# Top-k attention, two experts' layers: threshold mask and its product merged into one VectorE instruction, negated maximum moved to GpSimd, new issue orders

## The chip, the cores and the metric

One core of one Trainium2 chip runs the whole kernel in one launch. The metric is device time in microseconds, of which several runs are taken. One more run is profiled, and all rows below are of that one execution. Engines are called by the names of the profile: PE (TensorE matmul), PEld (its weight loads), DVE (VectorE), ACT (ScalarE), POOL (GpSimd) and SP (SyncE).

## The reference

Only the attention is touched. The mixture of experts and the last layer that follow it are the same in both kernels.

```python
B, H, S, D = q.shape                      # 4, 8, 576, 64, float32
scores = scale * np.matmul(q, k.transpose(0, 1, 3, 2))
kth = np.partition(scores, -32, axis=-1)[..., -32:-31]
mask = scores >= kth
scores = np.where(mask, scores, -1000000000.0)
scores = scores - np.max(scores, axis=-1, keepdims=True)
attn = np.exp(scores)
attn = attn / (np.sum(attn, axis=-1, keepdims=True) + 1e-09)
return np.matmul(attn, v).astype(np.float32)
```

## The kernel before

The 32 heads are taken as 16 pairs. A pair gives 9 tiles of 128 query rows by 576 scores, four per head and one that holds the last 64 rows of both, so there are 144 tiles (`TILES`). `attend_quick` (L175) treats them one after the other. Five instruction streams, one per engine, are written out by hand and meet at semaphores that count tiles; within an engine instructions start in the written order.

What happens to tile t, in order of the data:

- PE multiplies q by k (`scores`, L437) into PSUM, two tiles at a time (the ninth of a pair alone); ACT copies the scores to SBUF (`save_scores`, L297). There are six `score` buffers.
- DVE finds the 8 largest of each of 8 chunks of 72 scores (L373), and then in three rounds of max and match_replace on these 64 candidates (L378, L384, L392, L402, L407) the largest 24 of the row. A tiny multiplication (L412) makes `edge` from the 24th.
- ACT takes the sign of every score against the edge (`take_sides`, L305), with a row sum `balance`. POOL multiplies score and sign (`rest`, L266), so that the scores under the edge can be ranked by magnitude; DVE takes 8 of them (L389) and picks the exact 32nd largest (`pick`, L395) into `thr`.
- DVE compares the scores with `thr` (L417, TENSOR_SCALAR is_ge, result 0 or 1 in `rests`). Meanwhile ACT negates and scales the row maximum (`negate_max`, L311) and computes the exponentials into `prob` (`exp`, L316, three `prob` buffers). POOL multiplies the two (`mask`, L271).
- PE transposes the masked row block in five pieces (`turn`, L446), ACT copies them to SBUF (`save_turned`, L322), PE multiplies with v and a column of ones (`values`, L455), ACT stores the result (`save_out`, L332, L335, L336).

DVE works in steps: step t holds the last part of tile t (`rest`), the rounds of tile t+2 (`chain`) and the chunk maxima of tile t+3 (`chunks`), interleaved so that a result is never needed by the next instruction. ACT's step t takes the sides of tile t+2, negates t+3, exponentiates t+2, stores t-2, saves scores of t+5 and copies the transposed t. PE's step t is turn t, values t-1, scores t+6. POOL alternates mask t and rest t+2. SP loads q, k and v of the next head pair (L230 to L238). After the attention, `check_quick` looks at whether the quick method held, and stage B and stage C follow.

Of the kernel before, what the change touches and what calls it, by code (L numbers as in the profile page):

```python
# [174 lines left out]
def attend_quick(nc, q_t, k_t, v, bank, ident, x_all, g):  # L175
# [4 lines left out]
    WRAP = 2 * NT  # L180
    with ExitStack() as ctx:
# [37 lines left out]
        masked = sem("masked")  # L219
# [38 lines left out]
        @block.gpsimd  # L258
        def _(pool):
            def rest(t, s):  # L260
# [5 lines left out]
                pool.tensor_tensor(rests[:, s % 2, :], score[:, s % SB, :], side[:, s % 2, :], ALU.mult).then_inc(rested, 1)  # L266

            def mask(t, s):

                wait_all(pool, (kept, t + 1), (exped, t + 1))  # L270
                pool.tensor_tensor(prob[:, s % PB, 0:S], prob[:, s % PB, 0:S], rests[:, s % 2, :], ALU.mult).then_inc(masked, 1)  # L271
# [12 lines left out]
            pool.wait_ge(const_set, g["N_CONST"])  # L284
            rest(0, 0)
            rest(1, 1)
            for t in range(TILES):
                mask(t, t % WRAP)
                if t + 2 < TILES:
                    rest(t + 2, (t + 2) % WRAP)  # L290

        @block.scalar
        def _(act):
            def save_scores(t, s):
                act.wait_ge(scored, t + 1)
                at_least(act, kept, t - SB + 1)
                act.activation(score[:, s % SB, :].rearrange("p (b s) -> p b s", b=2),  # L297
                               score_ps[s % 2][:, :, 0:HALF], ACT.Copy).then_inc(saved, 1)

            def take_sides(t, s):  # L300
# [4 lines left out]
                act.activation(side[:, s % 2, :], score[:, s % SB, :], ACT.Sign, bias=g["edge"][:, t:t + 1],  # L305
                               scale=-EDGE_SCALE, accum_out=balance[:, s % PB:s % PB + 1]).then_inc(sided, 1)

            def negate_max(t, s):

                act.wait_ge(max_found, t + 1)  # L310
                act.activation(neg_max[:, s % SB:s % SB + 1], top[:, s % SB, 0:1], ACT.Copy, scale=-SCALE).then_inc(max_ready, 1)  # L311

            def exp(t, s):
                act.wait_ge(max_ready, t + 1)
                at_least(act, turned, t - PB + 1)
                act.activation(prob[:, s % PB, 0:S], score[:, s % SB, :], ACT.Exp,  # L316
                               bias=neg_max[:, s % SB:s % SB + 1], scale=SCALE).then_inc(exped, 1)

            def save_turned(t, s):
                act.wait_ge(turned, t + 1)  # L320
                at_least(act, summed, t - 1)
                act.activation(prob_t[:, s % 2, :, :].rearrange("p c q -> p (c q)"), turned_ps[:, 0:QW],  # L322
                               ACT.Copy).then_inc(turned_sb, 1)

            def save_out(t, s):
                act.wait_ge(summed, t + 1)
                i, j = divmod(t, NT)
                o = out_ps[s % 2]
# [10 lines left out]
            for t in range(4):  # L339
                save_scores(t, t)  # L340
            for t in range(2):
                negate_max(t, t)
                exp(t, t)
            take_sides(0, 0)
            save_scores(4, 4)
            take_sides(1, 1)
            negate_max(2, 2)
            for t in range(TILES):
                if t + 2 < TILES:
                    take_sides(t + 2, (t + 2) % WRAP)  # L350
                if t + 3 < TILES:
                    negate_max(t + 3, (t + 3) % WRAP)
                if t + 2 < TILES:
                    exp(t + 2, (t + 2) % WRAP)
                if t >= 2:
                    save_out(t - 2, (t - 2) % WRAP)
                if t + 5 < TILES:
                    save_scores(t + 5, (t + 5) % WRAP)
                save_turned(t, t % WRAP)
            for t in range(TILES - 2, TILES):  # L360
                save_out(t, t % WRAP)

        @block.vector
        def _(dve):
            def step(t, s, rest, chain, chunks):

                c, sc = t + 2, (s + 2) % WRAP
                a, sa = t + 3, (s + 3) % WRAP
                jc, buf = sc % SB, cand[:, sc % 2, :]

                def candidates(*chunks):
                    for n in chunks:
                        ins = dve.max(cand[:, sa % 2, 8 * n:8 * n + 8], score[:, sa % SB, n * CW:(n + 1) * CW])  # L373
                    return ins
# [10 lines left out]
                if chunks:  # L385
                    candidates(1, 2)
                if rest:
                    wait_all(dve, (rested, t + 1))
                    dve.max(top[:, s % SB, SURE:TOPK], rests[:, s % 2, :]).then_inc(rest_found, 1)  # L389
# [3 lines left out]
                if rest:  # L393
                    wait_all(dve, (rest_found, t + 1), (sided, t + 1))
                    dve.scalar_tensor_tensor(out=pick[:, :], in0=g["counts"][:, :], scalar=balance[:, s % PB:s % PB + 1],  # L395
                                             in1=top[:, s % SB, SURE - 1:TOPK], op0=ALU.is_equal, op1=ALU.mult,
                                             accum_out=g["thr"][:, t:t + 1]).then_inc(picked, 1)
                if chunks:
                    candidates(3)
# [3 lines left out]
                if chunks:  # L403
                    candidates(4, 5)
# [3 lines left out]
                if chunks:  # L408
                    candidates(6)
                if chain:  # L410
                    wait_all(dve, (sure_found, c + 1))
                    dve.tensor_scalar(g["edge"][:, c:c + 1], top[:, jc, SURE - 1:SURE], EDGE, None, ALU.mult).then_inc(edge_ready, 1)  # L412
                if chunks:
                    candidates(7).then_inc(cand_done, 1)
                if rest:
                    wait_all(dve, (picked, t + 1))
                    dve.tensor_scalar(rests[:, s % 2, :], score[:, s % SB, :], g["thr"][:, t:t + 1], None, ALU.is_ge).then_inc(kept, 1)  # L417

            dve.wait_ge(const_set, g["N_CONST"])
            for t in range(-3, TILES):  # L420
                step(t, t % WRAP, rest=t >= 0, chain=0 <= t + 2 < TILES, chunks=t + 3 < TILES)
# [3 lines left out]
        def _(pe):  # L425
            def scores(unit):
# [4 lines left out]
                for half in range(2):  # L431
                    for t in unit:
                        s = t % WRAP
                        par, j = divmod(s, NT)
                        c, h = divmod(j, 2)
                        rows = slice(h * DH, (h + 1) * DH) if c < FULL else slice(0, P)
                        ins = pe.matmul(score_ps[s % 2][:, half, 0:HALF], q_sb[par][rows, c * P:(c + 1) * P],  # L437
                                        k_sb[par][rows, half * HALF:(half + 1) * HALF], start=True, stop=True)
# [3 lines left out]
            def turn(t, s):  # L442
                pe.wait_ge(masked, t + 1)
                at_least(pe, turned_sb, t)
                for c in range(KC):
                    ins = pe.transpose(turned_ps[:, c * P:(c + 1) * P], prob[:, s % PB, c * P:(c + 1) * P], ident[:, :])  # L446
                ins.then_inc(turned, 1)

            def values(t, s):
# [3 lines left out]
                for c in range(KC):  # L453
                    k = P if c < FULL else TAIL
                    ins = pe.matmul(out_ps[s % 2], prob_t[0:k, s % 2, c, :], v_sb[s // NT][0:k, c, :],  # L455
# [6 lines left out]
            for t in range(0, 6, 2):  # L462
                scores(first_of[t])
            for t in range(TILES):
# [1136 lines left out]
```

## Time and profile before

| | |
|---|---|
| median of 3 runs | 1136.62 us (1136.6 to 1136.92) |
| profiled execution, first to last instruction (span) | 1135.6 us |
| mean granted PE clock | 0.967 of full |
| busy: PE, DVE, ACT, POOL | 923.3, 782.8, 566.9, 520.3 us |

The profiled execution has no device time of its own beside its span; the runs' median is 1.0 us above the span. Durations of single instructions overlap their neighbours a little on the engine, so the pace of an engine is read from start to start. Averages over the span mix stages: the attention lasts to about 532 us, where DVE is nearly always busy; after about 615 us PE is.

### The profile page before, as it was taken

What the parts mean: (1) busy time and instruction counts of PE and PEld (TensorE: products, weight loads), DVE (VectorE), ACT (ScalarE), POOL (GpSimd) and SP (SyncE); (2) the same over time, 40 slices, a digit from 0 to 9 for tenths busy, and PEclk for the clock granted to TensorE, in tenths of its full rate; (3) what the DMA queues carried; (4) which work ended last, traced back from release to release, by engine and by line L of the source; (5) the groups of instructions that cost most, each with busy time, mean ns of one, the idle gap of its engine ahead of it and who ended that gap; (6) DMA issues with size and microseconds to landing.
All of it is one profiled execution on the core that took longest, in us unless ns stands there. A gap on an engine that the chain in (4) does not pass through costs nothing. (4 is left out here: it accounts for less than half of the span.)

```text
span 1135.6 us, 21100 instructions
## 1 busy us (share of the span) xinstructions
PE 923.3 (81%) x6187; PEld 784.4 (69%) x6187; DVE 782.8 (69%) x3404; ACT 566.9 (50%) x1298; POOL 520.3 (46%) x452
## 2 busy tenths in 40 slices
PE   5777777777777777775846899999999999999985
PEld 3656565655656565654536789898888989888874
DVE  6999999999999999995973352443525344352523
ACT  5888888888888888884312221212212122331211
POOL 4777777777777777775532011111111111441101
PEclk9999999999999999999875899999999999999997
DMA  2001111101011111000813001000010002200000
GB/s 67 29 29 33 33 34 34 33 12 34 23 33 34 33 34 34 12 1 3 314 55 133 8 13 38 10 28 18 18 31 15 28 18 92 92 18 25 13 10 8
DMA packets 38187, 43.56 MB, mean 38 GB/s; under 512 B 24785, under 2 KB 24785, under 8 KB 38098
## 3 DMA queue, kind: packets, MB, share of 16 engines
q1 hardware_dynamic: 34738, 32.06, 8.9%
q0 software_dynamic: 3360, 10.49, 2.8%
q8 instruction: 35, 0.57, 0.2%
q14 instruction: 54, 0.44, 0.1%
HBM read 70.84 MB, written 9.96 MB: 71 GB/s over the span
## 5 line engine op out<-in xcount | busy, mean ns | idle before, releaser
L373 DVE MAX8 cand<-score 128x8 f32<-128x72 f32 x1152 | 227.9, 223 | 8.1 <-ACT score L297 8.1
L266 POOL TENSOR_TENSOR rests<-score,side 128x576 f32<-128x576 f32 x144 | 203.3, 1412 | 62.2 <-DVE pick L395 51.1
L271 POOL TENSOR_TENSOR prob<-prob,rests 128x576 f32<-128x576 f32 x144 | 202.3, 1405 | 56.7 <-DVE rests L417 56.7
L446 PE MATMUL bank<-ident,prob 128*128 128x128 f32 x720 | 111.3, 286 | 137.1 <-POOL prob L271 137.1
L455 PE MATMUL bank<-v_sb,prob_t 128*128 128x129 f32 (+1 forms) x1440 | 213.1, 285 | 0.0
L446 PEld LDWEIGHTS bank<-ident,prob 128*128 128x128 f32 x720 | 76.9, 142 | 185.9 <-POOL prob L271 185.9
L455 PEld LDWEIGHTS bank<-v_sb,prob_t 128*128 128x128 f32 (+1 forms) x1440 | 183.2, 190 | 17.6 <-issue 0.2
L322 ACT ACTIVATE prob_t<-bank 128x640 f32<-128x640 f32 x144 | 101.6, 705 | 86.2 <-PE bank L446 86.1
L417 DVE TENSOR_SCALAR rests<-score,bounds 128x576 f32<-128x576 f32 x144 | 130.6, 907 | 0.1
L437 PE MATMUL bank<-k_sb,q_sb 64*128 64x288 f32 (+1 forms) x576 | 115.6, 434 | 7.7 <-DMA k_sb<-k_t 6.3
L305 ACT ACTIVATE side<-score,bounds 128x576 f32<-128x576 f32 x144 | 110.7, 769 | 2.2 <-DVE bounds L412 2.2
L316 ACT ACTIVATE prob<-score,neg_max 128x576 f32<-128x576 f32 x144 | 109.7, 762 | 0.1
L389 DVE MAX8 top<-rests 128x8 f32<-128x576 f32 x144 | 107.0, 743 | 3.2 <-POOL rests L266 3.2
L1246 POOL TENSOR_SCALAR stat<-stat 128x1 f32<-128x1 f32 x20 | 4.5, 227 | 213.1 <-DVE stat L1401 213.0
L297 ACT ACTIVATE score<-bank 128x576 f32<-128x576 f32 x144 | 93.0, 647 | 9.6 <-PE bank L437 7.6
L1478 PE MATMUL bank<-h_t_hi,w_hi 128*128 128x256 f32 x320 | 90.4, 282 | 4.6 <-DVE w_lo L1453 4.6
L1478 PE MATMUL bank<-x_t_hi,w_hi 128*128 128x256 f32 x320 | 91.5, 286 | 1.4 <-DVE x_t_lo L1360 1.4
L1304 ACT ACTIVATE e<-bank,stat 128x1024 f32<-128x1024 f32 x20 | 24.2, 1209 | 136.7 <-DVE stat L1386 136.7
L1478 PE MATMUL bank<-x_t_hi,w_lo 128*128 128x256 f32 x320 | 90.6, 283 | 0.0
L1478 PE MATMUL bank<-x_t_lo,w_hi 128*128 128x256 f32 x320 | 90.5, 283 | 0.0
L1478 PE MATMUL bank<-h_t_hi,w_lo 128*128 128x256 f32 x320 | 90.4, 282 | 0.0
L1478 PE MATMUL bank<-h_t_lo,w_hi 128*128 128x256 f32 x320 | 90.1, 282 | 0.0
(179 smaller groups left out, 1982.7 us busy)
## 6 DMA issues: line engine op xcount, KB each, us to landing
raw<-w SPq DMA_DIRECT2D x22, 2048.0 KB
q_sb<-q_t SPq DMA_DIRECT2D x16, 320.0 KB, 2.9
k_sb<-k_t SPq DMA_DIRECT2D x16, 288.0 KB, 3.3
v_sb<-v SPq DMA_DIRECT2D x32, 128.0 KB, 2.3
x_rows<-x_n SPq DMA_DIRECT2D x16, 256.0 KB
win_sb<-w_in SPq DMA_DIRECT2D x1, 2048.0 KB, 9.2
wout_sb<-w_out SPq DMA_DIRECT2D x1, 2048.0 KB, 14.5
v_sb<-v SPq DMA_DIRECT2D x32, 16.0 KB, 2.2
```

Of the source, the lines that this page charges most:

```text
L266: pool.tensor_tensor(rests[:, s % 2, :], score[:, s % SB, :], side[:, s % 2, :], ALU.mult).then_inc(rested, 1)
L271: pool.tensor_tensor(prob[:, s % PB, 0:S], prob[:, s % PB, 0:S], rests[:, s % 2, :], ALU.mult).then_inc(masked, 1)
L305: act.activation(side[:, s % 2, :], score[:, s % SB, :], ACT.Sign, bias=g["edge"][:, t:t + 1], scale=-EDGE_SCALE, accum_out=balance[:, s % ...
L316: act.activation(prob[:, s % PB, 0:S], score[:, s % SB, :], ACT.Exp, bias=neg_max[:, s % SB:s % SB + 1], scale=SCALE).then_inc(exped, 1)
L322: act.activation(prob_t[:, s % 2, :, :].rearrange("p c q -> p (c q)"), turned_ps[:, 0:QW], ACT.Copy).then_inc(turned_sb, 1)
L373: ins = dve.max(cand[:, sa % 2, 8 * n:8 * n + 8], score[:, sa % SB, n * CW:(n + 1) * CW])
L389: dve.max(top[:, s % SB, SURE:TOPK], rests[:, s % 2, :]).then_inc(rest_found, 1)
L417: dve.tensor_scalar(rests[:, s % 2, :], score[:, s % SB, :], g["thr"][:, t:t + 1], None, ALU.is_ge).then_inc(kept, 1)
L437: ins = pe.matmul(score_ps[s % 2][:, half, 0:HALF], q_sb[par][rows, c * P:(c + 1) * P], k_sb[par][rows, half * HALF:(half + 1) * HALF], st ...
L446: ins = pe.transpose(turned_ps[:, c * P:(c + 1) * P], prob[:, s % PB, c * P:(c + 1) * P], ident[:, :])
L455: ins = pe.matmul(out_ps[s % 2], prob_t[0:k, s % 2, c, :], v_sb[s // NT][0:k, c, :], start=(c == 0), stop=(c == KC - 1))
L1478: ins = pe.matmul(dst, lhs[a][:, c, l_at], rhs[b][:, c, r_at], start=(c == 0 and n == 0), stop=(c == chunks - 1 and n == len(parts) - 1))
```

## The change

The keep mask and its product with the exponentials become one DVE scalar_tensor_tensor: (score is_ge thr) mult prob, written in place to `prob`. POOL's `mask` and its semaphore `masked` are gone, and `rests` now only holds POOL's `rest`. The merged instruction waits for `exped` as well as `picked`; PE's `turn` waits for `kept`. `negate_max` moves from ACT to POOL. ACT, DVE, PE and POOL issue in new orders. PE runs the scores 8 tiles ahead in place of 6, and the values 2 tiles behind in place of 1. Buffer numbers are now taken from t itself, which names the same buffers.

```diff
@@ gpsimd
-                at_least(pool, masked, t - 1)
-                at_least(pool, picked, t)
+                at_least(pool, rest_found, t - 1)
                 pool.tensor_tensor(rests[...], score[...], side[...], ALU.mult).then_inc(rested, 1)
-            def mask(t, s):
-                wait_all(pool, (kept, t + 1), (exped, t + 1))
-                pool.tensor_tensor(prob[...], prob[...], rests[...], ALU.mult).then_inc(masked, 1)
+            def negate_max(t):
+                pool.wait_ge(max_found, t + 1)
+                at_least(pool, exped, t - SB + 1)
+                pool.tensor_scalar(neg_max[:, t % SB:t % SB + 1], top[:, t % SB, 0:1], -SCALE, 0.0, ALU.mult,
+                                   ALU.add).then_inc(max_ready, 1)
...
-            rest(0, 0)
-            rest(1, 1)
-            for t in range(TILES):
-                mask(t, t % WRAP)
-                if t + 2 < TILES:
-                    rest(t + 2, (t + 2) % WRAP)
+            for t in range(-2, TILES):
+                if 0 <= t + 1 < TILES:
+                    rest(t + 1)
+                if t + 2 < TILES:
+                    negate_max(t + 2)
@@ scalar (the old order is L339 to L361)
-            def negate_max(t, s):
-                act.wait_ge(max_found, t + 1)
-                act.activation(neg_max[...], top[...], ACT.Copy, scale=-SCALE).then_inc(max_ready, 1)
+            for t in range(-6, TILES + 4):
+                if there(t + 6):
+                    save_scores(t + 6)
+                if there(t + 1):
+                    exp(t + 1)
+                if there(t - 4):
+                    save_out(t - 4)
+                if there(t - 2):
+                    save_turned(t - 2)
+                if there(t + 3):
+                    take_sides(t + 3)
@@ vector, one step; c = t + 2, a = t + 3 (the old order is L376 to L417)
                 if chain:
                     dve.max(top[:, jc, 0:8], buf).then_inc(max_found, 1)
-                    candidates(0)
+                    candidates(0, 1)
                     dve.match_replace(buf, top[:, jc, 0:8], buf, NEG).then_inc(left_two, 1)
-                    candidates(1, 2)
-                    dve.max(top[:, s % SB, SURE:TOPK], rests[:, s % 2, :]).then_inc(rest_found, 1)
+                    candidates(2, 3)
                     dve.max(top[:, jc, 8:16], buf).then_inc(second_found, 1)
-                    dve.scalar_tensor_tensor(out=pick[:, :], ...).then_inc(picked, 1)
-                    candidates(3)
+                    candidates(4, 5)
                     dve.match_replace(buf, top[:, jc, 8:16], buf, NEG).then_inc(left_three, 1)
-                    candidates(4, 5)
+                    dve.max(top[:, t % SB, SURE:TOPK], rests[:, t % 2, :]).then_inc(rest_found, 1)
                     dve.max(top[:, jc, 16:SURE], buf).then_inc(sure_found, 1)
                     candidates(6)
+                    dve.scalar_tensor_tensor(out=pick[:, :], ...).then_inc(picked, 1)
                     dve.tensor_scalar(g["edge"][:, c:c + 1], ...).then_inc(edge_ready, 1)
                     candidates(7).then_inc(cand_done, 1)
-                    wait_all(dve, (picked, t + 1))
-                    dve.tensor_scalar(rests[:, s % 2, :], score[:, s % SB, :], g["thr"][:, t:t + 1], None, ALU.is_ge).then_inc(kept, 1)
+                    wait_all(dve, (picked, t + 1), (exped, t + 1))
+                    dve.scalar_tensor_tensor(out=prob[:, t % PB, 0:S], in0=score[:, t % SB, :], scalar=g["thr"][:, t:t + 1],
+                                             in1=prob[:, t % PB, 0:S], op0=ALU.is_ge, op1=ALU.mult).then_inc(kept, 1)
@@ tensor
-                pe.wait_ge(masked, t + 1)
+                pe.wait_ge(kept, t + 1)
...
-            for t in range(0, 6, 2):
-                scores(first_of[t])
-            for t in range(TILES):
-                turn(t, t % WRAP)
-                if t >= 1:
-                    values(t - 1, (t - 1) % WRAP)
-                if t + 6 in first_of:
-                    scores(first_of[t + 6])
-            values(TILES - 1, (TILES - 1) % WRAP)
+            for t in range(-8, TILES + 2):
+                if t >= 2:
+                    values(t - 2)
+                if 0 <= t < TILES:
+                    turn(t)
+                if t + 8 in first_of:
+                    scores(first_of[t + 8])
```

## Rows read from the trace of the kernel before

**Rows 1.** Busy time by stage: stretch, its length, each engine's busy us (instructions), clock, DMA.
```profile
20.00:560.00 540.00, 396.95 (x2822) 318.63 (x2823) 526.03 (x2862) 427.33 (x1018) 410.43 (x309) 0.99 0.12 38
620.00:1136.00 516.00, 484.48 (x3091) 433.23 (x3090) 207.76 (x419) 116.74 (x241) 79.46 (x118) 0.98 0.08 27
```

**Rows 2.** Timeline, one DVE step: start, us, engine line op tiles [idle before <-releaser].
```profile
299.77 0.91 DVE L417 TENSOR_SCALAR rests<-score,bounds 128x576 f32<-128x576 f32 x1
300.60 0.21 DVE L378 MAX8 top<-cand 128x8 f32<-128x64 f32 x1
...
301.33 0.74 DVE L389 MAX8 top<-rests 128x8 f32<-128x576 f32 x1
...
301.99 0.21 DVE L392 MAX8 top<-cand 128x8 f32<-128x64 f32 x1
302.12 0.22 DVE L395 SCALAR_TENSOR_TENSOR pick<-counts,balance,top 128x9 f32<-128x9 f32 x1
302.26 0.08 DVE L395 DVE_READ_ACCUMULATOR pick<-counts,balance,top 128x1 f32 x1
...
302.52 1.42 POOL L266 TENSOR_TENSOR rests<-score,side 128x576 f32<-128x576 f32 x1 [0.36 <-DVE pick L395]
...
303.33 0.92 DVE L417 TENSOR_SCALAR rests<-score,bounds 128x576 f32<-128x576 f32 x1
```

**Rows 3.** L417 alone, all 144: min/median/max ns.
```profile
L417 DVE TENSOR_SCALAR rests<-score,bounds x144: 519/909/1325, 18.3 to 526.2; 128x576 f32<-128x576 f32 x144
```

**Rows 4.** Timeline of the attention's end, DVE against POOL.
```profile
519.72 1.41 POOL L266 TENSOR_TENSOR rests<-score,side 128x576 f32<-128x576 f32 x1 [0.20 <-DVE pick L395]
520.11 1.32 DVE L417 TENSOR_SCALAR rests<-score,bounds 128x576 f32<-128x576 f32 x1
521.52 1.40 POOL L271 TENSOR_TENSOR prob<-prob,rests 128x576 f32<-128x576 f32 x1 [0.39 <-DVE rests L417]
522.14 0.80 DVE L395 SCALAR_TENSOR_TENSOR pick<-counts,balance,top 128x9 f32<-128x9 f32 x1
```

**Rows 5.** DVE groups by shape after the attention: line op tiles xcount | busy us, mean ns.
```profile
L1004 DVE TENSOR_TENSOR x_all<-tile_of,slot_no 128x612 f32<-128x612 f32 x1 | 0.8, 796 | 0.0
L941 DVE SCALAR_TENSOR_TENSOR mod_b<-mod_f,bias_sb 128x144 f32<-128x144 f32 x1 | 0.3, 308 | 0.0
```

**Rows 6.** Timeline, ACT and PE in the same step.
```profile
300.06 0.77 ACT L305 ACTIVATE side<-score,bounds 128x576 f32<-128x576 f32 x1
300.85 0.20 ACT L311 ACTIVATE neg_max<-top 128x1 f32<-128x1 f32 x1
300.96 0.76 ACT L316 ACTIVATE prob<-score,neg_max 128x576 f32<-128x576 f32 x1
301.63 0.20 ACT L332 ACTIVATE x_all<-bank 128x65 f32<-128x65 f32 x1
301.73 0.64 ACT L297 ACTIVATE score<-bank 128x576 f32<-128x576 f32 x1
302.22 0.76 PE L446 MATMUL bank<-ident,prob 128*128 128x128 f32 x5 [1.49 <-POOL prob L271]
303.02 0.71 ACT L322 ACTIVATE prob_t<-bank 128x640 f32<-128x640 f32 x1 [0.65 <-PE bank L446]
304.13 1.13 PE L437 MATMUL bank<-k_sb,q_sb 64*128 64x288 f32 x7
```

**Rows 7.** Timeline of the start.
```profile
12.27 2.29 PE L437 MATMUL bank<-k_sb,q_sb 64*128 64x288 f32 x8 [1.34 <-ACT score L297]
13.84 0.76 ACT L305 ACTIVATE side<-score,bounds 128x576 f32<-128x576 f32 x1
14.84 1.40 POOL L266 TENSOR_TENSOR rests<-score,side 128x576 f32<-128x576 f32 x1 [11.11 <-ACT side L305]
16.28 0.76 DVE L389 MAX8 top<-rests 128x8 f32<-128x576 f32 x1 [1.92 <-POOL rests L266]
18.30 0.88 DVE L417 TENSOR_SCALAR rests<-score,bounds 128x576 f32<-128x576 f32 x1
20.71 1.33 PE L446 MATMUL bank<-ident,prob 128*128 128x128 f32 x5 [6.15 <-POOL prob L271]
27.84 0.77 PE L446 MATMUL bank<-ident,prob 128*128 128x128 f32 x5 [0.15 <-POOL prob L271]
```

**Rows 8.** Timeline of the last DVE steps and what is left behind them.
```profile
517.13 0.91 DVE L417 TENSOR_SCALAR rests<-score,bounds 128x576 f32<-128x576 f32 x1
520.04 0.15 DVE L412 TENSOR_SCALAR bounds<-top 128x1 f32<-128x1 f32 x1
528.75 2.89 PEld L455 LDWEIGHTS bank<-v_sb,prob_t 128*128 128x128 f32 x20
532.10 0.22 ACT L336 ACTIVATE x_all<-bank 64x65 f32<-64x65 f32 x1
```

**Rows 9.** The page's costliest groups: POOL's small operation that is nearest to the moved one.
```profile
L1246 POOL TENSOR_SCALAR stat<-stat 128x1 f32<-128x1 f32 x20 | 4.5, 227 | 213.1 <-DVE stat L1401 213.0
```

More of the change, by code:

```diff
@@ L284, in _, with save_scores, take_sides @@
             pool.wait_ge(const_set, g["N_CONST"])
-            rest(0, 0)
-            rest(1, 1)
-            for t in range(TILES):
-                mask(t, t % WRAP)
+            for t in range(-2, TILES):
+                if 0 <= t + 1 < TILES:
+                    rest(t + 1)
                 if t + 2 < TILES:
-                    rest(t + 2, (t + 2) % WRAP)
+                    negate_max(t + 2)
         @block.scalar
         def _(act):
-            def save_scores(t, s):
+            def save_scores(t):
                 act.wait_ge(scored, t + 1)
                 at_least(act, kept, t - SB + 1)
-                act.activation(score[:, s % SB, :].rearrange("p (b s) -> p b s", b=2),
-                               score_ps[s % 2][:, :, 0:HALF], ACT.Copy).then_inc(saved, 1)
-            def take_sides(t, s):
+                act.activation(score[:, t % SB, :].rearrange("p (b s) -> p b s", b=2),
+                               score_ps[t % 2][:, :, 0:HALF], ACT.Copy).then_inc(saved, 1)
+            def take_sides(t):
                 act.wait_ge(edge_ready, t + 1)
@@ L304, in take_sides, with exp, save_turned, save_out @@
                 at_least(act, picked, t - PB + 1)
[L305 to L313 removed]
+                act.activation(side[:, t % 2, :], score[:, t % SB, :], ACT.Sign, bias=g["edge"][:, t:t + 1],
+                               scale=-EDGE_SCALE, accum_out=balance[:, t % PB:t % PB + 1]).then_inc(sided, 1)
+            def exp(t):
                 act.wait_ge(max_ready, t + 1)
                 at_least(act, turned, t - PB + 1)
[L316 to L319 removed]
+                act.activation(prob[:, t % PB, 0:S], score[:, t % SB, :], ACT.Exp,
+                               bias=neg_max[:, t % SB:t % SB + 1], scale=SCALE).then_inc(exped, 1)
+            def save_turned(t):
                 act.wait_ge(turned, t + 1)
                 at_least(act, summed, t - 1)
[L322 removed]
+                act.activation(prob_t[:, t % 2, :, :].rearrange("p c q -> p (c q)"), turned_ps[:, 0:QW],
                                ACT.Copy).then_inc(turned_sb, 1)
[L325 removed]
+            def save_out(t):
                 act.wait_ge(summed, t + 1)
                 i, j = divmod(t, NT)
[L328 removed]
+                o = out_ps[t % 2]
                 if j < 2 * FULL:
@@ L337, in save_out, with there, step @@
                                    ACT.Copy).then_inc(out_saved, 1)
[L339 to L347, printed above, removed]
-            for t in range(TILES):
-                if t + 2 < TILES:
[L350 to L361, printed above, removed]
+            def there(t):
+                return 0 <= t < TILES
+            for t in range(-6, TILES + 4):
[9 more added lines that the diff above has]
+                    take_sides(t + 3)
         @block.vector
         def _(dve):
[L365 to L369, printed above, removed]
+            def step(t, rest, chain, chunks):
+                c, a = t + 2, t + 3
+                jc, buf = c % SB, cand[:, c % 2, :]
                 def candidates(*chunks):
                     for n in chunks:
-                        ins = dve.max(cand[:, sa % 2, 8 * n:8 * n + 8], score[:, sa % SB, n * CW:(n + 1) * CW])
+                        ins = dve.max(cand[:, a % 2, 8 * n:8 * n + 8], score[:, a % SB, n * CW:(n + 1) * CW])
                     return ins
@@ L392, in step @@
                     dve.max(top[:, jc, 8:16], buf).then_inc(second_found, 1)
[L393 to L397, printed above, removed]
                 if chunks:
-                    candidates(3)
+                    candidates(4, 5)
                 if chain:
@@ L402, in step @@
                     dve.match_replace(buf, top[:, jc, 8:16], buf, NEG).then_inc(left_three, 1)
-                if chunks:
-                    candidates(4, 5)
+                if rest:
+                    wait_all(dve, (rested, t + 1))
+                    dve.max(top[:, t % SB, SURE:TOPK], rests[:, t % 2, :]).then_inc(rest_found, 1)
                 if chain:
@@ L409, in step @@
                     candidates(6)
+                if rest:
+                    wait_all(dve, (rest_found, t + 1), (sided, t + 1))
+                    dve.scalar_tensor_tensor(out=pick[:, :], in0=g["counts"][:, :], scalar=balance[:, t % PB:t % PB + 1],
+                                             in1=top[:, t % SB, SURE - 1:TOPK], op0=ALU.is_equal, op1=ALU.mult,
+                                             accum_out=g["thr"][:, t:t + 1]).then_inc(picked, 1)
                 if chain:
```

27 lines of the change are left out of this document (10 added, 17 removed).

## The prediction

> **What bounds the kernel now.** I read the table by stages first. From 20 to 560 us DVE is busy 526 of 540 us, and the other 14 lie mostly behind the last tile; PE has 397, ACT 427, POOL 410 [rows 1]. After 620 us PE is busy 94% and the change touches nothing there. So the question is what one DVE step costs, and whether anything else can become late. L417 starts at 18.30 for tile 0 and at 517.13 for tile 140 [rows 7, 8]: (517.13 - 18.30) / 140 = 3.563 us per tile, and no row of DVE inside shows idle time.
>
> Then I read one step by starts [rows 2]. L417 holds DVE from 299.77 to 300.60, 0.83 us. But busy is not the same as working. The median of L417 is 0.909 and its minimum 0.519 [rows 3]; the reader should ask what it does in the 0.39 between. At 303.33 it starts while POOL's L266 (302.52 for 1.42) runs to 303.94, and ends at 304.25, 0.31 after POOL. At the end of the stage again: it starts at 520.11, POOL ends at 521.13, and it ends at 521.43, again 0.30 later [rows 4]. L417 is held until POOL is done. The same happens to an instruction with two SBUF tensors: pick (L395), 0.22 us in the step, took 0.80 at 522.14 and ended at 522.94 with POOL's L271 (522.92) [rows 2, 4]. So VectorE waits for a POOL multiply inside instructions that count as busy.
>
> **DVE, the path.** The merged instruction replaces L417. No row shows it at 576 elements. Its nearest rows are a two-tensor operation of 612 elements, 796 ns, and a scalar_tensor_tensor of 144, 308 ns [rows 5]. The slope is (796 - 308) / 468 = 1.043 ns per element, so 576 take 308 + 432 x 1.043 = 758 ns. Consecutive DVE instructions overlap by 0.08 (L389: 0.74 long, the next starts after 0.66; L417: 0.91 and 0.83) [rows 2], so it should hold DVE for 0.68. Bounds: 0.66, the slot of the equally long L389, and 0.76, no overlap. Gain per step 0.83 - 0.68 = 0.15, bounds 0.07 to 0.17. With more digits (3.563 per step, of which the rest without L417 is 2.73) the new period is 3.41. The same instructions otherwise fill the step, and their new places keep a producer at least one instruction from its consumer. The closest is pick to the merged instruction: pick's accumulator is out 0.22 after its start (302.12 to 302.34), and edge and the last chunk, some 0.34 of starts, lie between.
>
> Here a rule speaks against the change. The Trainium skill (VectorE: DVE Perf Modes, "The perf-mode tier table") says that a float32 tensor_scalar in SBUF runs at two elements per cycle and an operation on two tensors at one. By that alone 0.52 becomes 0.76, and 144 x 0.24 = 35 us would be lost; the 0.519 minimum agrees with it, the 0.909 median is what the kernel pays.
>
> **Does POOL still hold DVE?** That decides the sum, so I lay out the phase of a steady step, with 0 at the step's first instruction and the period 3.41, from the slots of DVE (0.13 for a small max or match, 0.66 for L389, 0.15 for pick, 0.06 for edge). L389 starts at 1.45, pick at 2.37, edge at 2.52, the merged instruction at 2.73, until 3.48. Edge is ready at 2.66 and releases take_sides on ACT: 0.77, and its accumulator to 0.86 more or less from the start at 2.70 to 2.85, so the sides are there at 3.6 to 3.75, which is 0.2 to 0.35 of the next step. POOL's rest, 1.41, then runs from about 0.35 to 1.76, and negate_max (0.23 by the nearest POOL row [rows 9]) to 2.05. POOL is idle when pick and the merged instruction come. The margin is 0.3 for pick and 1.0 for the merged instruction. Rest itself is needed by L389 one step later, at 1.45 of the step after: 3 us of cover. If that cover were gone DVE would wait for it, as at 16.28 [rows 7].
>
> The Trainium skill (SBUF — State Buffer, "Who interferes with whom") says that a DVE instruction with two SBUF inputs and a GpSimd instruction that reads SBUF exclude each other for a whole instruction. The 0.80 of pick [rows 4] agrees, and by it the place of POOL's multiply is all that separates the forecast from the slower case below.
>
> **The added waits.** The merged instruction also waits for exp. Behind it on DVE stands everything, so this wait is dangerous. ACT's work per step by starts [rows 6]: sides 0.79 (300.06 to 300.85), exp 0.67, store 0.10, scores 0.58 (0.64 less overlap), turned copy 0.62: 2.76 of 3.41; before it was 0.11 more with negate_max, which now costs POOL 0.23, in place of the 1.41 of the mask. In ACT's order: sides end at 0.15 to 0.3 of the step, scores to 0.9, exp to 1.6, store to 1.7, turned copy to 2.3, idle to 2.7. But scores come from PE. turn waits for ACT's copy of the tile before (one PSUM buffer), so it starts at about 2.3; five transposes hold PE for 0.6, then a pair of scores takes 1.44 (303.82 to 305.26; the last seven of eight are 304.13 for 1.13) [rows 6], so they are there at 4.35, that is 0.94 of the next step. Then save_scores ends at 1.6, exp at 2.3, against 2.73 where DVE wants it: margin 0.4 in 64 such steps (four pairs in nine tiles), more in the others. The turned copy then ends at 2.95, sides start 0.2 late, and POOL's rest and negate_max end near 2.2: still before pick at 2.37. PE's load is 0.6 + 1.4 for turn and values and 0.7 for scores, 2.7 of 3.41. save_scores also waits for the tile whose `score` buffer it takes, kept at 0.07 of the step, before its place. SP's loads are asked for a whole head pair, about 30 us, ahead; their order on SP does not change. I cost all of these at nothing, hidden under DVE.
>
> **Start.** Before, take_sides of tile 0 stands behind two exps and starts at 13.84, POOL's rest at 14.84, and DVE waits 1.92 [rows 7]. In the new order it stands behind the fourth save_scores only, at about 12.1, rest ends at 14.5, and L389 comes at its place at 15.0. Then the second score pair (12.27 for 2.29), a save, sides, another save and exp of tile 0 follow on ACT, done at 16.85; the first merged instruction starts at 16.9 to 17.1 (POOL's second rest ends at 17.15) against 18.30. Gain 1.2. PE is at the slow pace until 27.8 (five transposes 1.33, later 0.77 [rows 7]). In the new order its first turns come later and farther apart, so slow blocks meet the ring above: some steps pay a few tenths. I take 0.7, bounds 0 to 3.
>
> **End.** Before, the last edge is at 520.19 and the last store at 532.32: 12.1 [rows 8]. After, one POOL multiply of 1.40 is gone from the way, but four tiles, not three, are still with PE and ACT, since the turned copy lags. From the edge: exp of 143 is done at 4.1, the cycles of turn (0.77), copy (0.70) and values (about 1.45 each, 20 loads in 2.89 [rows 8]) on PE then end at 12.9. Loss 0.8, bounds -1 to 2.
>
> **Sum.** 141 steps up to the last edge: 141 x 0.153 = 21.6 less; start 1.2 less, slow blocks 0.7 more, end 0.8 more: 21.3 less. Against the profile's span 1135.6 that is 1114.3. The runs' median is 1.0 above, so 1115.3.
>
> **Rivals.**
> 1. The ring wins a part: exp comes after 2.73 in the steps with a pair of scores. For it: a margin of only 0.4 out of modelled ends of matmuls. Against: before, ACT waits for PE too, up to 0.65 [rows 6], and DVE never. Price: 0.25 late in 64 steps gives 16 back, 1131.
> 2. The wait takes the place of the wait removed (slower). Mechanism: POOL's multiply is running when the merged instruction comes, and it pays, as L417 did, 0.39 on top: 0.68 + 0.39 = 1.07 against 0.83, +0.24 x 144 = 35, so 1171. It decides from 0.15 of mean wait per step. It needs rest to start at 1.3 of the step or later, in place of 0.35, so sides one us later than laid out. For it: pick and L417 both show the hold [rows 3, 4], and the new instruction is the longest candidate yet. Against: edge alone starts sides, and that ties POOL to DVE.
> 3. PE keeps the slow pace of the start for longer. A ring with 1.33 for the turn and 2.29 for the scores is 1.5 longer, 1.1 beyond the margin: 64 x 1.1 - 21 = +49, 1186. Granted clock 0.99 over the stage [rows 1] and a PE load hardly changed speak against it.
> 4. It does nothing: the instruction takes no overlap (0.76) and the rivals' small waits eat the remaining 0.07 per step, 1136.
>
> **How the numbers follow.** Forecast, 1110 to 1127 with all bounds (144 x 0.17 = 24.5 and 1 at the start give 1111, nearly 1110; 0.07 per step gives 1127): chance 0.80. Rival 1: 0.08. Rival 4: 0.03. Rival 2: 0.06. Rival 3: 0.03. Faster by over 0.2% (2.3 us, about what a measurement can tell here): forecast and most of rival 1, 0.87; within: 0.04; slower: 0.09. The range is that of the forecast, a little wider above, 1110 to 1128, and leaves out 0.2.
>
> **What would show it.** Right: period between merged instructions 3.41, its duration 0.75 to 0.77 with a minimum equal to the median, no DVE idle before it; POOL's L266 starting about 0.35 into a step and over before pick. Wrong: durations of it above 0.9 that end with a POOL row (rival 2); idle before it put down to exp, every second step (rival 1), with PE blocks at 1.33 (rival 3). It would be wrong as a whole if something after 532 us moved, where I change nothing.

## Result and the profile after

The changed kernel takes 1125.7 us in the median (1125.15 to 1127.11) against 1136.61 before: ratio 0.9907, interval 0.9893 to 0.9921 (the ratios here are those of the measurement, which differ by a few hundredths of a per cent from the quotient of two medians). That is 10.9 us less, inside the predicted range, but only half of the 21.3 that the sum gave. The profiled execution, whose own run took 1125.15, has a span of 1123.4.

The page and the table by stages of the kernel after, as in [rows 1]:

```profile
span 1123.4 us, 21093 instructions
L262 POOL TENSOR_TENSOR rests<-score,side 128x576 f32<-128x576 f32 x144 | 202.8, 1408 | 275.6 <-ACT side L302 275.6
L397 DVE SCALAR_TENSOR_TENSOR prob<-score,bounds,prob 128x576 f32<-128x576 f32 x144 | 116.0, 805 | 3.6 <-ACT prob L308 1.5
```
```profile
20.00:540.00 520.00, 401.90 (x2744) 315.02 (x2743) 501.68 (x2834) 400.62 (x870) 229.10 (x306) 0.98 0.11 32
```

POOL has lost its 202 us of mask, and its rest now waits for the sides only. L397 on its own, where [rows 3] had 519/909/1325:

```profile
L397 DVE SCALAR_TENSOR_TENSOR prob<-score,bounds,prob x144: 793/803/820, 17.7 to 513.0; 128x576 f32<-128x576 f32 x144
```

Minimum, median and maximum are within 4%: it is never held by POOL. But it is 45 ns longer than the 758 of the sum. A steady step in the timeline, as in [rows 2]:

```profile
300.45 0.81 DVE L397 SCALAR_TENSOR_TENSOR prob<-score,bounds,prob 128x576 f32<-128x576 f32 x1
...
301.17 0.23 DVE L360 MAX8 top<-cand 128x8 f32<-128x64 f32 x1
...
301.38 1.41 POOL L262 TENSOR_TENSOR rests<-score,side 128x576 f32<-128x576 f32 x1 [1.49 <-ACT side L302]
...
302.62 0.75 DVE L379 MAX8 top<-rests 128x8 f32<-128x576 f32 x1
302.76 0.19 POOL L268 TENSOR_SCALAR neg_max<-top 128x1 f32<-128x1 f32 x1
...
303.55 0.22 DVE L387 SCALAR_TENSOR_TENSOR pick<-counts,balance,top 128x9 f32<-128x9 f32 x1
...
303.90 0.80 DVE L397 SCALAR_TENSOR_TENSOR prob<-score,bounds,prob 128x576 f32<-128x576 f32 x1
```

The reader should see three things. L397 holds DVE for 0.72 (300.45 to 301.17), not 0.68. POOL starts 0.21 into the step, where the laid-out phase had 0.35, and is idle when pick and L397 come. The step is 303.90 - 300.45 = 3.45; most are 3.44. L379, a maximum with one SBUF input, runs its first 0.17 us beside POOL's multiply and still takes 0.75: not every VectorE instruction is held.

Not all of them. The starts of L397 for tiles 20 to 29 are 87.84, 91.28, 94.84, 98.30, 101.97, 105.43, 108.87, 112.32, 115.75, 119.19; their differences:

```
3.44  3.56  3.46  3.67  3.46  3.44  3.45  3.43  3.44
```

This repeats every nine tiles, 31.35 to 31.37 us in place of 9 x 3.44 = 30.96, and at the start one step of 4.47 stands out. The window of the 3.67, with what comes late:

```profile
97.76 0.71 ACT L314 ACTIVATE prob_t<-bank 128x640 f32<-128x640 f32 x1
98.62 0.74 PE L426 MATMUL bank<-ident,prob 128*128 128x128 f32 x5 [0.62 <-ACT prob_t L314]
99.28 1.24 PE L417 MATMUL bank<-k_sb,q_sb 64*128 64x288 f32 x8
100.55 0.65 ACT L294 ACTIVATE score<-bank 128x576 f32<-128x576 f32 x1 [1.33 <-PE bank L417]
101.10 0.77 ACT L308 ACTIVATE prob<-score,neg_max 128x576 f32<-128x576 f32 x1
101.87 0.71 ACT L314 ACTIVATE prob_t<-bank 128x640 f32<-128x640 f32 x1
101.97 0.82 DVE L397 SCALAR_TENSOR_TENSOR prob<-score,bounds,prob 128x576 f32<-128x576 f32 x1
```

The chain of rival 1, link by link: turned copy, transposes, scores, save, exp (done at 101.87), and L397 at 101.97, 0.23 later than its place. The next turned copy stands behind that exp on ACT (101.87), and the next transposes wait for it, so the chain closes on itself; it is called the ring below. The start, where [rows 7] had DVE waiting at 16.28:

```profile
16.10 1.45 DVE L387 SCALAR_TENSOR_TENSOR pick<-counts,balance,top 128x9 f32<-128x9 f32 x1
16.11 1.43 POOL L262 TENSOR_TENSOR rests<-score,side 128x576 f32<-128x576 f32 x1 [1.52 <-ACT side L302]
...
17.70 0.80 DVE L397 SCALAR_TENSOR_TENSOR prob<-score,bounds,prob 128x576 f32<-128x576 f32 x1
...
32.49 0.82 DVE L397 SCALAR_TENSOR_TENSOR prob<-score,bounds,prob 128x576 f32<-128x576 f32 x1 [0.95 <-ACT prob L308]
```

And the end, as in [rows 8]:

```profile
508.58 0.15 DVE L392 TENSOR_SCALAR bounds<-top 128x1 f32<-128x1 f32 x1
...
521.44 0.22 ACT L328 ACTIVATE x_all<-bank 64x65 f32<-64x65 f32 x1
```

The balance of the attention: the first L397 starts 0.60 earlier than L417 did (17.70, 18.30). From there to the end of the last edge (508.73, before 520.19) it is 491.03 in place of 501.89, 10.86 less. From the edge to the last store it is 12.93 in place of 12.13. So 0.60 + 10.86 - 0.80 = 10.66 us less at the last store (521.66, 532.32), close to the 10.9 of the medians. The span of this execution is 12.2 shorter. The other 1.5 lie mostly in the last stage, which the change doesn't touch: PE's first two blocks of products on the chain took 13.27 and 12.93 us, before 14.21 and 13.44, at a mean granted clock of 0.86 and 0.88, before 0.79 and 0.85. One more term of the comparison: in each run of the changed kernel the device time is 1.7 to 1.8 us above the span, where the sum added 1.0. An estimate from that: the profiled execution of the kernel before took some 1137.3, 0.7 above the median.

### The profile page after: what moved, and what is told of

It reads as the page before. It is cut to its first block and busy times, and to the rows that moved or that the text cites. A ratio compares the mean times of both kernels' runs of the same rounds, so it can differ in the third digit from the quotient of the medians.

```text
span 1123.4 us, 21093 instructions
## 1 busy us (share of the span) xinstructions
PE 938.6 (84%) x6187; PEld 787.4 (70%) x6187; DVE 770.4 (69%) x3404; ACT 543.9 (48%) x1154; POOL 340.3 (30%) x452
## 5 line engine op out<-in xcount | busy, mean ns | idle before, releaser
L355 DVE MAX8 cand<-score 128x8 f32<-128x72 f32 x1152 | 217.6, 221 | 8.1 <-ACT score L294 8.1
L435 PE MATMUL bank<-v_sb,prob_t 128*128 128x129 f32 (+1 forms) x1440 | 218.6, 289 | 0.0
L426 PE MATMUL bank<-ident,prob 128*128 128x128 f32 x720 | 107.3, 280 | 106.7 <-ACT prob_t L314 106.7
L397 DVE SCALAR_TENSOR_TENSOR prob<-score,bounds,prob 128x576 f32<-128x576 f32 x144 | 116.0, 805 | 3.6 <-ACT prob L308 1.5
L417 PE MATMUL bank<-k_sb,q_sb 64*128 64x288 f32 (+1 forms) x576 | 103.5, 448 | 9.8 <-DMA k_sb<-k_t 5.1
L379 DVE MAX8 top<-rests 128x8 f32<-128x576 f32 x144 | 108.3, 752 | 0.0
L314 ACT ACTIVATE prob_t<-bank 128x640 f32<-128x640 f32 x144 | 102.3, 710 | 2.1 <-PE bank L426 1.7
L1338 DVE TENSOR_TENSOR y_t_lo<-bank,y_t_hi 128x256 fp32r<-128x256 f32 x40 | 17.0, 425 | 96.4 <-ACT y_t_hi L1263 96.4
L417 PEld LDWEIGHTS bank<-k_sb,q_sb 64*128 64x128 f32 (+1 forms) x576 | 58.4, 197 | 31.2 <-issue 20.2
```

The costliest lines, as they stand in the source:

```text
L314: act.activation(prob_t[:, t % 2, :, :].rearrange("p c q -> p (c q)"), turned_ps[:, 0:QW], ACT.Copy).then_inc(turned_sb, 1)
L355: ins = dve.max(cand[:, a % 2, 8 * n:8 * n + 8], score[:, a % SB, n * CW:(n + 1) * CW])
L379: dve.max(top[:, t % SB, SURE:TOPK], rests[:, t % 2, :]).then_inc(rest_found, 1)
L397: dve.scalar_tensor_tensor(out=prob[:, t % PB, 0:S], in0=score[:, t % SB, :], scalar=g["thr"][:, t:t + 1], in1=prob[:, t % PB, 0:S], op0=A ...
L417: ins = pe.matmul(score_ps[t % 2][:, half, 0:HALF], q_sb[i % 2][rows, c * P:(c + 1) * P], k_sb[i % 2][rows, half * HALF:(half + 1) * HALF] ...
L435: ins = pe.matmul(out_ps[t % 2], prob_t[0:k, t % 2, c, :], v_sb[t // NT % 2][0:k, c, :], start=(c == 0), stop=(c == KC - 1))
```

## Experiments

Two questions were open: why the step is 3.44 and not 3.41, and what lengthens the steps. A third was whether merging or the orders bring the gain. Medians of before beside these runs were 1136.65 to 1137.09.

**Is it writing over its own input?**

```diff
-                    dve.scalar_tensor_tensor(out=prob[:, t % PB, 0:S], ...
+                    dve.scalar_tensor_tensor(out=kept_prob[:, t % PB, 0:S], ...
```

> The changed kernel, but the merged instruction writes into a buffer of its own (kept_prob) in place of writing over the exponentials it reads; PE transposes from there. The merged instruction took 803 ns in the median against 758 forecast. Theory A (the extra 45 ns come from writing over its own input): 758 ns, step 3.44 to 3.40 us, about 4.6 to 6 us less, 1120 to 1121. Theory B (they belong to the operation itself, a comparison with a per-row scalar and a product on two SBUF tensors of this length): 803 ns again, 1125.7.

1126.43 us (ratio to before 0.9908, 0.9893 to 0.9923), the same as the changed kernel. The instruction is as long as before:

```profile
L398 DVE SCALAR_TENSOR_TENSOR kept_prob<-score,bounds,prob x144: 790/804/820, 17.7 to 512.9; 128x576 f32<-128x576 f32 x144
```

Theory A falls. The steps of 3.67 and 3.56 are there too.

**Scores ahead of the transposes.**

```diff
             for t in range(-8, TILES + 2):
                 if t >= 2:
                     values(t - 2)
+                if t + 8 in first_of:
+                    scores(first_of[t + 8])
                 if 0 <= t < TILES:
                     turn(t)
-                if t + 8 in first_of:
-                    scores(first_of[t + 8])
```

> The changed kernel, but PE issues the scores of t+8 ahead of the transposes of t. Theory ring (transposes wait for ACT's copy, scores stand behind them, the save and exp of ACT behind those, and the merged instruction behind exp): the steps of 3.67 and 3.57 us that come once each in nine tiles, and the single step of 4.47 at the start, go back to 3.44, 6 us less: 1119.7. Rival (these steps are long for POOL's hold on a two-tensor instruction): no change, 1125.7, since sides are not started earlier than edge allows.

1119.35 us (0.9849, 0.9835 to 0.9862), 6.3 below the changed kernel. Every step up to tile 140 is 3.43 to 3.45, the 4.47 at the start is gone, and L397 waits for nobody: the first tile starts at 17.60, the last at 506.49 in place of 512.98. The ring cost 6.3 us.

**The merged instruction alone, in the old orders.**

```diff
-                    wait_all(dve, (picked, t + 1))
-                    dve.tensor_scalar(rests[:, s % 2, :], score[:, s % SB, :], g["thr"][:, t:t + 1], None, ALU.is_ge).then_inc(kept, 1)
+                    wait_all(dve, (picked, t + 1), (exped, t + 1))
+                    dve.scalar_tensor_tensor(out=prob[:, s % PB, 0:S], in0=score[:, s % SB, :], scalar=g["thr"][:, t:t + 1],
+                                             in1=prob[:, s % PB, 0:S], op0=ALU.is_ge, op1=ALU.mult).then_inc(kept, 1)
```

> The kernel before with the merged instruction alone: POOL's mask is gone, all orders and the place of the negated maximum as before, and POOL's rest still waits for pick. Theory hold (a two-tensor DVE instruction waits until a running POOL multiply is over): rest starts 0.4 us after pick starts and runs 1.41, the merged instruction comes 1.2 after pick, so it lasts 0.8 + 0.6, step 3.56 - 0.83 + 0.72 + 0.6 = 4.05 us, about 1206. Rival (no hold on this instruction, the new orders are not needed for the gain): step 3.44, 1119.

1177.63 us (1.0363, 1.0347 to 1.0378): 41 us slower than before. The timeline shows the hold that rival 2 described:

```profile
302.93 1.40 POOL L265 TENSOR_TENSOR rests<-score,side 128x576 f32<-128x576 f32 x1 [2.46 <-DVE pick L388]
...
303.74 1.20 DVE L410 SCALAR_TENSOR_TENSOR prob<-score,bounds,prob 128x576 f32<-128x576 f32 x1
```

It starts at 303.74, POOL is done at 304.33, it ends at 304.94, 0.61 after. The step is 3.86, not the 4.05 expected: the hold from its start is 0.59, but the first 0.2 us of the instruction pass under it, so that it costs 0.4. L417 in [rows 2] shows the same: 0.52 alone, done 0.31 after POOL.

**POOL's rest moved onto pick.**

```diff
-                at_least(pool, rest_found, t - 1)
+                at_least(pool, rest_found, t)
```

> The changed kernel, but POOL's rest also waits until DVE's maximum over the rest of the tile before (L379) is found, so that it starts about 0.1 us before pick. Nothing needs it earlier. Theory hold: pick waits for the whole multiply, 1.2 to 1.4 us per step, step 4.6 to 4.8 us, about 1300. Rival (no hold): 1125.7.

1287.25 us (1.1324, 1.1303 to 1.1345). Nothing needs the result earlier; only the moment of POOL's multiply has changed.

```profile
303.04 1.41 POOL L262 TENSOR_TENSOR rests<-score,side 128x576 f32<-128x576 f32 x1 [3.07 <-DVE top L379]
303.08 1.40 DVE L387 SCALAR_TENSOR_TENSOR pick<-counts,balance,top 128x9 f32<-128x9 f32 x1
```
```profile
L387 DVE SCALAR_TENSOR_TENSOR pick<-counts,balance,top x144: 222/1395/1447, 15.9 to 674.0; 128x9 f32<-128x9 f32 x144
```

A nine-element instruction takes 1.40 us and ends with POOL. The step is 4.63, 1.19 more.

**Each operation alone.** Seven instructions on DVE behind the last tile, three times each, every one with a wait behind it.

```diff
+                alone(dve.tensor_tensor(o, a, b, ALU.mult))
+                alone(dve.scalar_tensor_tensor(out=o, in0=a, scalar=th, in1=b, op0=ALU.mult, op1=ALU.mult))
+                alone(dve.scalar_tensor_tensor(out=o, in0=a, scalar=th, in1=b, op0=ALU.is_ge, op1=ALU.mult))
+                alone(dve.scalar_tensor_tensor(out=o, in0=a, scalar=0.5, in1=b, op0=ALU.is_ge, op1=ALU.mult))
...
+                alone(dve.tensor_scalar(o, a, th, None, ALU.is_ge))
```

> Scores first on PE, and behind the last tile DVE runs seven extra instructions three times, each alone with a wait behind it, on buffers nobody else uses any more (results unused; the run's time isn't to be compared). Theory per element: the two-tensor product of 576 elements takes 758 ns and every scalar_tensor_tensor of 576 some 790 to 805, while 144 elements take 308, so the extra grows with length; the steeper rate would then have been invisible in the 144-element row. Rival (the extra comes from company: ACT reading the same score buffer at that moment): all of them 758 alone. The comparison (tensor_scalar) is 519 by either.

What the diff leaves out is the third again, with 288 and with 144 elements. The answers per line, in the order of issue:

```profile
L412 DVE TENSOR_TENSOR rests<-score,rests x3: 757/759/759, 507.5 to 517.1; 128x576 f32<-128x576 f32 x3
```
```profile
L413 DVE SCALAR_TENSOR_TENSOR rests<-score,bounds,rests x3: 819/819/820, 508.3 to 517.9; 128x576 f32<-128x576 f32 x3
```
```profile
L414 DVE SCALAR_TENSOR_TENSOR rests<-score,bounds,rests x3: 819/819/820, 509.2 to 518.8; 128x576 f32<-128x576 f32 x3
```
```profile
L415 DVE SCALAR_TENSOR_TENSOR rests<-score,rests x3: 757/758/759, 510.0 to 519.6; 128x576 f32<-128x576 f32 x3
```
```profile
L416 DVE SCALAR_TENSOR_TENSOR rests<-score,bounds,rests x3: 517/518/519, 510.8 to 520.4; 128x288 f32<-128x288 f32 x3
```
```profile
L417 DVE SCALAR_TENSOR_TENSOR rests<-score,bounds,rests x3: 369/369/369, 511.4 to 521.0; 128x144 f32<-128x144 f32 x3
```
```profile
L418 DVE TENSOR_SCALAR rests<-score,bounds x3: 520/520/520, 511.8 to 521.4; 128x576 f32<-128x576 f32 x3
```

Neither theory was right. With an immediate scalar (a constant in the instruction) the operation takes 758, to the nanosecond what the sum had. With a per-row scalar read from SBUF (`bounds` among the inputs) it takes 61 more, at 576 elements and at 144 alike (369 against the 308 of [rows 5], whose inputs name no tensor for the scalar). At the three lengths measured it is a fixed price of the scalar's source, not one per element (576 and 288 elements differ by 301 ns, 1.05 per element). Neither company nor the comparison has a part in it.

How much of the 61 is paid in the step can't be read from 803 - 758. The durations of all DVE rows of the steps shift together from one execution to the next: L397's median is 803 in the changed kernel, 789 with scores first and 832 in this run, and the maximum of 576 elements (L379) goes with it, 753, 740 and 782 in the mean. From start to start nothing moves: L397 holds DVE for 0.72 and L379 for 0.67 in all three. So the merged instruction holds DVE 0.05 longer than L379 does, and 0.04 longer than the 0.68 of the sum.

**The negated maximum back on ACT**, in the changed kernel, ahead of exp.

```diff
@@ gpsimd
-                if t + 2 < TILES:
-                    negate_max(t + 2)
@@ scalar
+                act.activation(neg_max[:, t % SB:t % SB + 1], top[:, t % SB, 0:1], ACT.Copy, scale=-SCALE).then_inc(max_ready, 1)
...
+                if there(t + 2):
+                    negate_max(t + 2)
```

> The changed kernel with the negated maximum back on ACT (ahead of exp), POOL left with its rest alone. Theory ring: ACT's 0.11 us stand in the ring only, so the plain steps stay at 3.44 and the two long steps in nine grow by about 0.1 each, 3 to 4 us more than 1125.7, 1129. Rival (ACT's load is free outside of the ring and the long steps have another cause): 1125.7.

1138.36 us (1.0013, 1.0004 to 1.0022), 12.7 above the changed kernel and three to four times what was expected: the whole gain of the change is gone. So I took the ring apart. The starts of ACT's turned copy (L314, here L310), from one to the next over nine tiles:

```
changed kernel      3.94  4.46  2.66  4.11  2.65  4.12  2.65  4.13  2.65   sum 31.37
negated max on ACT  4.02  4.56  2.75  4.20  2.73  4.22  2.73  4.22  2.73   sum 32.16
```

The first sum is DVE's pace over nine tiles, above its own 30.96. Where scores are in the way a round takes 3.9 to 4.5, without them 2.65, ACT's own work. Both expectations took it that a long round is made good by the next step. It isn't: the rounds add up, and ACT's 0.09 is paid in each of nine: 0.79 per nine tiles, 12.6 over 16 head pairs, which is the 12.7.

**The same, with scores first.**

```diff
@@ scalar
+                if there(t + 2):
+                    negate_max(t + 2)
@@ tensor
+                if t + 8 in first_of:
+                    scores(first_of[t + 8])
                 if 0 <= t < TILES:
                     turn(t)
```

> Scores first on PE, and the negated maximum back on ACT. Moving it back cost 12.7 us where scores stood behind the transposes. Theory ring (that cost is 0.11 us in each of nine consecutive waits of one chain, and scores first takes the chain apart): ACT is busy some 2.9 of 3.44 us, so it costs nothing here, 1119 to 1121. Rival (the 12.7 are the price of the operation on ACT whatever PE does): 1132.

1119.59 us (0.9852, 0.9839 to 0.9866), 0.2 from the kernel with scores first. The same 0.2 us operation costs 12.7 or nothing, by what PE issues first.

**The orders alone**, with the mask in two steps.

```diff
+                    dve.tensor_scalar(keeps[:, t % 2, :], score[:, t % SB, :], g["thr"][:, t:t + 1], None, ALU.is_ge).then_inc(kept, 1)
...
+                pool.tensor_tensor(prob[:, t % PB, 0:S], prob[:, t % PB, 0:S], keeps[:, t % 2, :], ALU.mult).then_inc(masked, 1)
```

> The changed kernel's orders and the negated maximum on POOL, but the mask made in two steps again: DVE compares (tensor_scalar, into a buffer of its own, waiting for exp as the merged instruction did), POOL multiplies behind rest and the negated maximum. Theory hold: POOL now runs two multiplies in a row from the step's start, 0.1 to 2.9 us, so pick at 2.4 waits about 0.5 and the comparison then takes its 0.52, step 3.44 - 0.72 + 0.44 + 0.5 = 3.67, about 1150. Rival (the orders bring the gain and merging adds nothing): about 1125 or less.

1132.4 us (0.9963, 0.995 to 0.9976).

```profile
301.56 0.74 DVE L387 MAX8 top<-rests 128x8 f32<-128x576 f32 x1
301.64 1.40 POOL L264 TENSOR_TENSOR rests<-score,side 128x576 f32<-128x576 f32 x1
...
302.49 0.58 DVE L395 SCALAR_TENSOR_TENSOR pick<-counts,balance,top 128x9 f32<-128x9 f32 x1
...
303.21 0.49 DVE L406 TENSOR_SCALAR keeps<-score,bounds 128x576 f32<-128x576 f32 x1
```

POOL's second multiply is over at 303.04, 2.9 into the step, as laid out. Pick, at 302.49, lasts 0.36 more than its 0.22, not the 0.5 expected, again because 0.2 pass under the hold; the comparison runs free in 0.49. The maximum at 301.56 runs beside POOL's multiply nearly from end to end and takes its usual 0.74: it is not held. The step is 3.52.

**The edge on POOL**, on top of scores first.

```diff
-                    dve.tensor_scalar(g["edge"][:, c:c + 1], top[:, jc, SURE - 1:SURE], EDGE, None, ALU.mult).then_inc(edge_ready, 1)
+                pool.wait_ge(sure_found, t + 1)
+                pool.tensor_scalar(g["edge"][:, t:t + 1], top[:, t % SB, SURE - 1:SURE], EDGE, 0.0, ALU.mult,
+                                   ALU.add).then_inc(edge_ready, 1)
```

> Scores first on PE, and the tiny multiplication that makes the edge moves from DVE to POOL, behind the negated maximum of the same tile. Theory (DVE's slots alone set the step): its 0.06 us slot is saved in each step, 3.44 to 3.38, 8 us below the kernel with scores first, 1111. Rival (POOL's small operation delays pick by its hold, 0.2, or sides come later and ACT's ring binds again): step 3.44 to 3.6, 1119 to 1140.

1114.27 us (0.981, 0.9797 to 0.9824), 5.1 below scores first where 8 were expected. The first step is 3.64, the next 58 are 3.37 to 3.41, most of them the expected 3.38. Then comes one of 3.71, and from there every step is 3.39 to 3.42, up to tile 140. The mean is 3.40. The two halves look different on POOL:

```profile
98.65 0.81 DVE L400 SCALAR_TENSOR_TENSOR prob<-score,bounds,prob 128x576 f32<-128x576 f32 x1
98.87 0.64 POOL L266 TENSOR_SCALAR bounds<-top 128x1 f32<-128x1 f32 x1
```
```profile
302.16 0.23 DVE L393 SCALAR_TENSOR_TENSOR pick<-counts,balance,top 128x9 f32<-128x9 f32 x1
302.19 0.19 POOL L266 TENSOR_SCALAR bounds<-top 128x1 f32<-128x1 f32 x1 [0.55 <-DVE top L388]
302.47 0.79 DVE L400 SCALAR_TENSOR_TENSOR prob<-score,bounds,prob 128x576 f32<-128x576 f32 x1
```

In the first half the edge, 0.19 us of work, takes 0.64 and ends 0.05 after the merged instruction: here VectorE holds POOL, so the hold works both ways. In the second half POOL's tiny instruction comes during pick, and pick holds DVE for 0.162 from start to start in place of 0.137, which is the difference of the steps; why it does was not tested. The turn between them: from 215 to 217 us PE ran at a granted clock of 0.50 (1.2 GHz), after 1.70 us idle (until 214.41), the scores and the exp behind them came late, and L400 waited 0.23 for exp. This version is 1.9% faster than the kernel before, and 11.4 us below the changed one.

## Why the prediction was half right

**What bounds the kernel: right.** The pace is DVE's step, and L417's length was a wait for POOL. The hold appeared in three experiments, at the place laid out for it each time.

**The merged instruction: the mechanism right, the size wrong.** The step "576 take 758 ns, slot 0.68" took its 144-element row from an instruction with an immediate scalar. The per-row scalar adds 61 ns alone and made the slot 0.72. With scores first, where L397 waits for nobody, the step is 3.441 and not 3.41: 0.122 gained per step, not 0.153, or 4.4 us less over 141 steps. The upper bound of the slot, 0.76, held it.

**Does POOL still hold DVE: not in the steady steps, as forecast, but with less room.** Rest starts at 0.2 to 1.1 of the step, never within reach of L397. In one step in nine it reaches pick, where the margin was to be 0.3:

```profile
96.64 1.41 POOL L262 TENSOR_TENSOR rests<-score,side 128x576 f32<-128x576 f32 x1 [2.87 <-ACT side L302]
...
97.96 0.21 DVE L387 SCALAR_TENSOR_TENSOR pick<-counts,balance,top 128x9 f32<-128x9 f32 x1
```

POOL is done 0.09 after pick has started, and pick is no longer for it. The rule of the Trainium skill (SBUF — State Buffer, "Who interferes with whom") is borne out by the 1.40 of pick and the 1.20 of the merged instruction. In the runs about 0.2 us of the held instruction pass under the hold, so that one of 0.59 cost 0.4. The rule on elements per cycle (the Trainium skill, VectorE: DVE Perf Modes, "The perf-mode tier table") agrees in its direction with 520 against 758 alone, though the comparison was measured at one length, which doesn't show its rate. What decided was the hold and not the rate, as forecast.

**The added wait: this step failed.** "Hidden under DVE, margin 0.4 in 64 such steps" looked at one step and let the next begin on time. Two things were missed. A block of scores for a single tile, four instructions of 128 rows, takes nearly as long as a pair's eight of 64 rows, where the prediction had "more in the others" as its margin. And it is followed one step later by the block of a pair, so two long rounds come in a row. The kernel after:

```profile
300.97 1.24 PE L417 MATMUL bank<-k_sb,q_sb 64*128 64x288 f32 x8
...
307.65 1.14 PE L417 MATMUL bank<-k_sb,q_sb 128*128 128x288 f32 x4
...
311.65 1.24 PE L417 MATMUL bank<-k_sb,q_sb 64*128 64x288 f32 x8
```

The two rounds are the 3.94 and 4.46 of the table above, 8.40 in place of 6.88. The others come as 4.12 and 2.65 in turn, 6.77 for two steps, so that there too the ring has only 0.05 a step to spare and not 0.4. An estimate from the table: with 2.65 in place of the 3.94 nine rounds would take 30.1, less than DVE's 30.96.

Rival 1 was named with the right links, at 0.08 and 16 us; it is true in 2 of 9 steps and costs 6.3 (the second experiment), of which the sum had 0.7 for the start. That is 5.6 us of the shortfall.

**Start and end.** The start gained 0.60, not 1.2: I had L397 wait for POOL's second rest, but pick came to it first, at 16.10, was held until 17.55, and L397 stands behind it. The end, from the last edge to the last store, lost the 0.80 of the sum.

**The sum of the misses:** 4.4 for the slot, 5.6 for the ring and 0.6 for the start are 10.6, against 21.3 - 10.7 at the last store, also 10.6. That the total still lies in the range is partly luck: its upper end stood for a slot of 0.76 and no waits, and the room that the slot left, the ring filled. The prediction also said that something moving behind 532 us, where nothing was changed, would speak against it as a whole; 1.5 us did move there, with the granted clock, and the attention is compared without them.

**Which part brings the gain.** The orders alone give 4.2 us, the merged instruction alone loses 41, together they give 10.9. The parts don't add up: the merged instruction needs POOL silent at its moment, and the new orders see to that. Of the orders only PE's place for the scores and the place of the negated maximum were tried by themselves, each in the changed kernel; with that PE order all of the gain hangs on the negated maximum being on POOL (12.7), with scores first none of it does. The new orders of ACT and DVE and the later values were not taken apart.

## What to carry to other kernels

Where VectorE and GpSimd both work on SBUF, ask of each VectorE instruction of a kind that a trace shows held (here the two-input ones and the comparison, not the maxima) what GpSimd is doing at its start, and shape GpSimd's moment, not only its load. Where a wait is added to the engine that sets the pace, follow the chain behind it around a whole period of the pattern (here nine tiles) and compare its sum with the bound engine's; a margin in one step is no margin if the next long step comes before it is used up. And take the duration of an instruction from a row with the same kinds of operands, scalars included, and compare slots, from start to start, where instructions follow each other closely.

## What was unexpected of the hardware

- A per-row scalar from SBUF costs scalar_tensor_tensor 61 ns alone, at both lengths that can be compared (819 against 758 at 576 elements, 369 against 308 at 144).
- A held VectorE instruction hides about 0.2 us of itself under the hold: 0.61 of the merged instruction's 0.80 remain after POOL is done, 0.31 of L417's 0.52.
- The hold works both ways: POOL's edge, 0.19 us alone, took 0.64 beside the merged instruction. A maximum over 576 elements on VectorE took its 0.74 beside a POOL multiply.
- The durations of closely following VectorE rows shift together between executions (L397's median 789, 803, 832); the slots from start to start do not (0.72).
- Scores of one tile by four instructions on 128 rows took 1.14 us, of two tiles by eight on 64 rows each 1.24.
